# The place of the doubled tile turn, of ScalarE's row copies and of the fifth block product in an expert layer

## What was changed

Tiles 0 and 1 of the next expert are turned in an expert's first step, tiles 2, 3 and 4 in the three steps after it. The gathers that fetch the rows are issued earlier to suit. Among the seven products the fifth goes ahead of the sixth. On ScalarE, `p1_copy` of the second step stands ahead of the row copies of tiles 1 to 4, of which 1 and 2 follow it directly and 3 and 4 come behind the first part's high half; and in three of four steps the copy of the weight sums stands ahead of the turned tile's. At the end of the stage the first turn for the dense network stands behind all rows.

```diff
@@ -289,7 +289,7 @@
         NEXT_AT = {FS1 + 1 + t: t for t in range(PT)}
         PRODUCTS = {1: (0, 0), 2: (1, 1), 3: (6, 2), 4: (2, 6), 5: (3, 3), 6: (4, 4), 7: (5, 5)}
         KEPT_TILES = range(UT[0], PT)
-        PRODUCT_ORDER = (1, 2, 6, 5, 7, 4, 3)
+        PRODUCT_ORDER = (1, 2, 5, 6, 7, 4, 3)
         chunks = [("w1", 0), ("w1", 1), ("w2", 0)]
         for q in range(Q):
             chunks += [(kind, n) for kind, n in (("w2", q + 1), ("w1", q + 2)) if n < Q]
@@ -341,7 +341,7 @@
 
         def turned_by(q):
 
-            return min((E - 1) * PT, PT * expert_of(q) + q % QE)
+            return min((E - 1) * PT, PT * expert_of(q) + (q % QE + 1 if q % QE else 0))
 
         def second_steps(q):
 
@@ -936,6 +936,10 @@
                 wait(pe, part_lo, 4 * q)
                 product(q, 1, 0)
                 product(q, 2, 2)
+                if q == 0:
+                    pe.wait_ge(ex["h_lo"], 2 * FS1)
+                pe.wait_ge(next_read, turned_by(q))
+                product(q, 5, 1)
                 if q > 0:
                     pe.wait_ge(w_lo, chunk_no["w2", q - 1] + 1)
                 if q == 0:
@@ -945,8 +949,6 @@
                 product(q, 6, 0)
                 if q == 0:
                     second_layer(ex, 0, 2 * FS1 - 1, FS1, body_steps(ex), ex_tiles)
-                pe.wait_ge(next_read, turned_by(q))
-                product(q, 5, 1)
                 add(2 if q <= QL else 1)
                 pe.wait_ge(middle_summed, 3 * q + 1)
                 product(q, 7, 0)
@@ -958,11 +960,11 @@
                 add(1)
                 if e < E - 1:
                     pe.wait_ge(part_lo, 4 * q + 2)
-                    turn_next(PT * e + p, 1)
+                    turn_next(turned_by(q), 1)
                 add(len(rows))
-                if e < E - 1 and p == QE - 1:
-                    pe.wait_ge(next_read, PT * e + p + 1)
-                    turn_next(PT * e + PT - 1, 1)
+                if e < E - 1 and p == 0:
+                    pe.wait_ge(next_read, PT * e + 1)
+                    turn_next(PT * e + 1, 1)
 
             def last_steps():
 
@@ -973,11 +975,9 @@
                         add_rows(Q - 1, f, t)
                 for t in KEPT_TILES:
                     for m in range(QL, Q):
-                        if t == PT - 1 and m == Q - 1:
-                            turn_tile(ml, 0, 0)
                         for f in range(2):
                             add_rows(m, f, t)
-                for t in range(1, EARLY):
+                for t in range(EARLY):
                     turn_tile(ml, t, t)
 
             def last_rows(i, fs, nsteps):
@@ -1321,18 +1321,21 @@
             def step(q):
 
                 e, p = expert_of(q), q % QE
-                if p == 1 and e > 1:
-                    for t in KEPT_TILES:
-                        copy_rows(e - 1, t)
                 act.wait_ge(product_done, products_to(1, q))
                 wait(act, part_summed, 4 * q - 3)
                 wait(act, middle_summed, 3 * q - 2)
                 act.activation(p1_copy, banks[0][:, 0:XC], ACT.Copy).then_inc(p1_copied, 1)
+                if p == 1 and e > 1:
+                    for t in range(1, UT[0]):
+                        copy_rows(e - 1, t)
                 if q < 2:
                     act.wait_ge(ex["y_used"], 2 * FS1)
                 elif q < QL + 2:
                     act.wait_ge(rows_summed, 2 * PT * (q - 1))
                 part_high(q, 0)
+                if p == 1 and e > 1:
+                    for t in KEPT_TILES:
+                        copy_rows(e - 1, t)
                 if q + 1 < Q:
                     weights_hi("w2", q + 1)
                 part_high(q, 1)
@@ -1340,19 +1343,20 @@
                     first_weights_hi(q + 2)
                 part_high(q, 2)
                 part_high(q, 3)
+                if q + 2 < Q and p < QE - 1:
+                    weight_sums_hi(q + 2)
                 if e < E - 1:
-                    next_own_hi(PT * e + p, 1)
-                    next_sums_hi(PT * e + p)
-                if q + 2 < Q:
+                    next_own_hi(turned_by(q), 1)
+                    next_sums_hi(turned_by(q))
+                if q + 2 < Q and p == QE - 1:
                     weight_sums_hi(q + 2)
-                if e < E - 1 and p == QE - 1:
-                    next_own_hi(PT * e + PT - 1, 1)
-                    next_sums_hi(PT * e + PT - 1)
                 if p == 0 and e > 1:
-                    for t in range(UT[0]):
-                        copy_rows(e - 1, t)
+                    copy_rows(e - 1, 0)
                 if q == 0:
                     store_unit(ex, 0, 1, FS1, body_steps(ex), ex_tiles)
+                if e < E - 1 and p == 0:
+                    next_own_hi(PT * e + 1, 1)
+                    next_sums_hi(PT * e + 1)
                 for n in {Q - 2: (0,), Q - 1: (1, 2)}.get(q, ()):
                     weights_hi("in", n)
 
@@ -1360,10 +1364,9 @@
 
                 for t in range(UT[0]):
                     copy_last_rows(t)
-                copy_last_rows(UT[0])
-                tile_hi(ml, 0, 0, 0)
-                copy_last_rows(UT[0] + 1)
-                for t in range(1, EARLY):
+                for t in KEPT_TILES:
+                    copy_last_rows(t)
+                for t in range(EARLY):
                     tile_hi(ml, t, t, 0)
 
             for ph in (ex, ml):
@@ -1799,9 +1802,9 @@
                 part_low(q, 2)
                 part_low(q, 3)
                 if e < E - 1:
-                    next_parts(PT * e + p, 1)
-                    if p == QE - 1:
-                        next_parts(PT * e + PT - 1, 1)
+                    next_parts(turned_by(q), 1)
+                    if p == 0:
+                        next_parts(PT * e + 1, 1)
 
             def general_dve():
                 overfull = dve.value_load(over_flag[0:1, 0:1], min_val=0, max_val=1)
@@ -1973,18 +1976,22 @@
             pool.wait_ge(idx_ready, 1)
             for t in range(UT[0], PT):
                 gather_x(0, t)
+            for t in range(UT[0]):
+                gather_x(1, t)
             weight_sums(0)
             first_weights_lo(0)
-            for t in range(PT):
+            for t in KEPT_TILES:
                 gather_x(1, t)
             weight_sums(1)
             first_weights_lo(1)
             weights_lo("w2", 0)
+            for t in range(2):
+                gather_x(2, t)
             for q in range(Q):
                 e, p = expert_of(q), q % QE
-                if e < E - 1:
-                    for t in ((0, 1), (2,), (3, 4), ())[p]:
-                        gather_x(e + 1, t)
+                for n, t in (((1, 2), (1, 3)), ((1, 4),), ((2, 0), (2, 1)), ())[p]:
+                    if e + n < E:
+                        gather_x(e + n, t)
                 if q + 1 < Q:
                     weights_lo("w2", q + 1)
                 if q + 2 < Q:
```

## The computation

```python
def _moe_ref(x, w_gate, w_noise, noise, w1, w2):   # N, D, E, F = 2304, 512, 8, 1024
    ...                                            # top2, top2_w: two experts of each token, their weights
    for e in range(E):
        for k in range(2):
            mask = top2[:, k] == e
            if not mask.any():
                continue
            h = np.maximum(x[mask] @ w1[e], 0.0)
            out[mask] += top2_w[mask, k, None] * (h @ w2[e])
    return out.astype(np.float32)
```

## Where the time went without the edit

| what | value |
|---|---|
| median of 3 runs | 1320.49 us (1318.39 to 1325.23) |
| the profiled execution's own time | 1324.07 us |
| span of its profile | 1322.3 us |
| mean granted TensorE clock | 0.972 of full speed |
| TensorE busy | 1235.7 us (93%) |
| VectorE busy | 777.0 us (59%) |
| GpSimd busy | 707.3 us (53%) |
| ScalarE busy | 593.1 us (45%) |
| the chain that ended last | TensorE 74%, ScalarE 8%, GpSimd 7%, VectorE 5% |

### Its profile

One profiled execution on the slowest core, in us unless ns is written; L12 is line 12 of the kernel. 1 busy time (PEld: TensorE's weight loads), 2 busy tenths in 40 slices (PEclk: granted clock), 3 DMA queues, 4 the chain that ended last, 5 costly groups with the idle time before them and its releaser, 6 DMA issues.

```text
span 1322.3 us, 20438 instructions
## 1 busy us (share of the span) xinstructions
PE 1235.7 (93%) x7498; PEld 1121.9 (85%) x7498; DVE 777.0 (59%) x1660; ACT 593.1 (45%) x1142; POOL 707.3 (53%) x579
## 2 busy tenths in 40 slices
PE   6999999999979888989898989898999999999998
PEld 6999999998867778888787878787898999999997
DVE  7888888888775455454545455444745545444443
ACT  6877777777732444444444444432321112111211
POOL 8999989989613477666666767655721101000000
PEclk9999999999988899989899999998999999999999
DMA  6544444545220332323232323335521102000000
GB/s 187 150 118 136 122 136 123 149 130 146 83 77 17 121 111 95 116 93 127 81 128 81 127 80 128 120 96 168 159 73 49 37 12 72 17 0 24 16 0 24
DMA packets 85292, 123.24 MB, mean 93 GB/s; under 512 B 11984, under 2 KB 49360, under 8 KB 85200
## 3 DMA queue, kind: packets, MB, share of 16 engines
q1 hardware_dynamic: 71680, 87.69, 23.3%
q0 software_dynamic: 6080, 19.93, 4.8%
q10 hardware_dynamic: 7440, 14.42, 3.0%
HBM read 82.43 MB, written 19.92 MB: 77 GB/s over the span
## 4 chain that ended last, share of the span: by engine, by line
PE 74%; ACT 8%; POOL 7%; DVE 5%; issue 4%; DMA 1%; ACTq 1%; DVEq 0%; POOLq 0%
PE h_ps L870 17%; PE h_ps L905 10%; PE o_acc L715 5%; PE y_ps L893 5%; PE y_ps L895 5%; PE y_ps L894 5%; PE y_ps L916 4%; PE y_ps L917 4%; PE y_ps L918 4%; POOL probs_lo L1916 3%; PE t_ps L905 3%; PE ring L666 2%; PE ring L679 2%; PE ring L680 2%; PE ring L667 2%
## 5 line engine op out<-in xcount | busy, mean ns | idle before, releaser
L870 PE MATMUL h_ps<-arena,region_a 128*128 128x384 f32 (+1 forms) x1536 | 254.0, 316 | 3.7 <-DVE arena L1705 3.7
L870 PEld LDWEIGHTS h_ps<-arena,region_a 128*128 128x128 f32 x1536 | 240.2, 191 | 11.4 <-DVE arena L1705 4.2
L1916 POOL TENSOR_TENSOR probs_lo<-probs,probs_hi 128x576 fp32r<-128x576 f32 x160 | 226.7, 1426 | 40.6 <-ACT probs_hi L1136 40.4
L1245 ACT ACTIVATE arena<-arena_words 128x384 fp32r<-128x384 f32 (+1 forms) x112 | 53.7, 479 | 289.0 <-DVE arena_words L1726 289.0
L1723 DVE TENSOR_SCALAR arena_words<-h_ps,alpha_sb 128x384 f32<-128x384 f32 (+1 forms) x112 | 62.7, 560 | 175.1 <-PE h_ps L870 174.4
L1498 DVE SCALAR_TENSOR_TENSOR probs<-ring,threshold,probs 128x576 f32<-128x576 f32 x160 | 130.5, 815 | 39.9 <-ACT probs L1128 38.7
L1128 ACT ACTIVATE probs<-ring 128x576 f32<-128x576 f32 x160 | 103.6, 647 | 67.7 <-PE ring L680 66.8
L1477 DVE TENSOR_REDUCE neg_max<-ring 128x1 f32<-128x576 f32 (+1 forms) x160 | 119.4, 748 | 9.5 <-PE ring L667 9.1
L1872 POOL TENSOR_TENSOR arena<-stage,arena 128x1024 fp32r<-128x1024 f32 x36 | 86.6, 2405 | 60.3 <-ACT arena L1074 44.7
L916 PE MATMUL y_ps<-arena,region_a 128*128 128x512 f32 x270 | 112.0, 415 | 0.3 <-DVE region_a L1774 0.3
L893 PE MATMUL y_ps<-arena 128*128 128x512 f32 x276 | 109.5, 397 | 0.0
(11 more groups left out here) (319 smaller groups left out, 2896.2 us busy)
## 6 DMA issues: line engine op xcount, KB each, us to landing
stage<-in_moe_w SPq DMA_DIRECT2D x56, 512.0 KB, 3.6
qk_parts<-qk_parts SPq DMA_DIRECT2D x120, 160.0 KB, 2.6
qk_raw<-in_qk SPq DMA_DIRECT2D x32, 320.0 KB, 3.3
expert_rows<-rows_out ACTq DMA_DIRECT2D x7, 768.0 KB, 3.7
v_nat<-in_v SPq DMA_DIRECT2D x16, 320.0 KB, 3.1
early<-in_moe_w SPq DMA_DIRECT2D x16, 256.0 KB, 4.4
x_rows<-stage SPq DMA_DIRECT2D x16, 256.0 KB, 2.9
stage<-in_moe_w_in SPq DMA_DIRECT2D x8, 512.0 KB, 3.5
```

The lines of the kernel that those rows point to most:

```text
L870: mm = pe.matmul(h_ps[:, c % 2, 0:width], wt, x[kind][:, cc, :], start=(n == 0), stop=(n == 3 * C - 1))
L1916: pool.tensor_tensor(probs_lo[:, m % 4, :], probs[:, m % 4, :], probs_hi[:, m % 4, :].bitcast(F32), ALU.subtract).then_inc(lo_done, 1)
```

## Expected

The prediction took TensorE to bound the expert stage. Savings of 17 and 6 us less 2.5 us lost made about 20 us, so 1301 us, taken as 1302 us, between 1293 and 1313.

## Timing with the edit

Faster: a run takes 2.7% less time than it did.

The changed kernel takes 1286.01 us (median of four runs, 1281.8 to 1291.75), the kernel before 1322.86 us (1318.39 to 1325.82): a ratio of 0.9727, with a 95% interval of 0.9677 to 0.9777. It is about 37 us faster, not 20. The profiled execution took 1285.24 us for a span of 1283.5 us.

The account below looks back on a forecast made before the run.

Parts of the forecast that it names:

- 17 + 6 - 2.5 = 20 us: Expert stage: 17 us saved before first products, 6 us at the second stop, 2.5 us lost in the first expert.
- The stop before an expert's first product: After the fourth pair's double turn: about 0.7 of 3.54 us stays, 2.8 us saved six times, 17 us.
- the releaser named by the view: Stop before an expert's first product: GpSimd's subtraction cannot release it; the wait is on the last tile's parts.
- The new waits around an expert's second step: With the double turn just before: 0.8 us waiting for the second turn and 0.8 us before the fifth product.
- the other stop: Before the sixth product of the second pair: 2.37 us idle behind ScalarE's row copies; the first expert has no old stop.
- the 2.3 us: Last expert's second stop: 2.3 us saved, since nothing is turned there.
- The 6 us forecast for this stop: Second stop: about 0.8 us saved in each of five experts and 2.3 us in the last.
- The first expert, forecast to lose 2.5 us: It has no old second stop and loses about 1.5 us, plus about 1 us from the fifth product's place.
- The fifth product's earlier place: First expert: the fifth product, now ahead of the old layer's last step, loses about 1 us more.
- The gathers, forecast free: The moved gathers have a pair of steps or more to land and cost nothing.
- The end of the stage: The later turn at the end of the expert stage moves under 1 us.

Follow-up runs that it names:

- the three other partial kernels: Kernel before with the double turn moved alone, 1308.24 us; with row copies and product order moved alone, 1298.02 us; changed kernel with old product order, 1290.26 us.

## Looking back

### Why the prediction was wrong

The main cause of the gain is that two stops of TensorE in an expert became short, the one before the next expert's first product and the one before the sixth product of the second step, and that such stops had cost twice: once as idle time and once more in the matmuls behind them, at a lower clock. (Seven of the eight experts run in the changed steps, numbered 1 to 7 here.) Five whole experts went from 320.51 to 285.68 us, 34.8 us less, where the whole kernel gained about 37: 21.1 us is idle time that went, and 13.7 us is the same matmuls running faster, because the mean granted clock rose from 0.94 to 1.00. With the old waits kept at their full length and only filled with spare matmuls, the clock was 1.00 as well, and the five experts took 15.3 us less.

- **The step that failed: the saving was put equal to the waits that go (17 + 6 - 2.5 = 20 us).** It had no term for the clock. The waits themselves came out: over the whole stage, from its first product to the dense network's, TensorE's idle time fell by 19.8 us, in part by luck, as the points below show. But its busy time for the same matmuls fell by 13.9 us as well, and the prediction put this at nothing. The profile before held it: the granted clock was 0.94 over five experts, and behind one expert's stops TensorE was busy without a gap for 5 us at 0.54 and most of 5 us at 0.66, where a matmul of 512 columns took 0.63 us in place of 0.40. The Trainium skill says of this clock, in "TensorE: Matmul & The Clock Gate", Part 1, that "the default state is throttled, and activity releases the throttle"; this trace agrees, with 0.54 behind a stop of 3.54 us, and so does the run with spare matmuls, with 1.00 once the stop was filled with work; but two of the six stops of about 3.5 us in the kernel before left the clock at 1.00.
- **The stop before an expert's first product, forecast to fall from 3.54 to 0.7 us: right.** It fell to 0.6 us, and the chain from the turn to the finished parts has kept its 3.89 us. It was also right that the releaser named by the view was not the one: GpSimd's subtraction was no longer named, and the stop went with the second turn.
- **The new waits around an expert's second step, forecast at 0.8 us before the second turn and 0.8 us before the fifth product: somewhat high.** They are 0.4 and 0.73 us.
- **Which experts have the other stop, before the sixth product of the second step: wrong.** The forecast gave it to experts 2 to 7, because the row copies are there from the second expert on. It was in experts 1 to 6. In the last expert, where no tile is turned, the sixth product had no stop at all, so nothing of the 2.3 us was to be had there; the first expert did have one, of 1.97 us. The 6 us forecast for this stop came out by luck: experts 2 to 6 saved 1.3 us of waiting each in place of 0.8, 6.5 us in all, and the last expert nothing.
- **The first expert, forecast to lose 2.5 us: right in size, and in part by luck.** From its first product to the next expert's it took 60.6 us before and 60.2 after; without the stop that ends this stretch, before the next expert's first product (3.49 and 0.61 us), which the forecast counted apart, it lost 2.4 us. The fifth product's earlier place cost 0.9 us, as forecast (the stop before the seventh product grew from 0.58 to 1.45 us). The rest came otherwise: stops of 1.97 and 1.23 us went, and a long one came before the second turn, which the timeline of the kernel after shows:

```profile
466.57 1.06 ACT L1096 ACTIVATE arena<-arena_words 128x1024 fp32r<-128x1024 f32 x1 [0.88 <-POOL arena_words L1892]
467.53 0.26 ACT L1107 ACTIVATE region_a_words<-h_ps 128x128 f32<-128x128 f32 x1
...
469.59 0.28 DVE L1765 TENSOR_TENSOR region_a<-h_ps,region_a 128x128 fp32r<-128x128 f32 x1
...
469.93 1.12 PE L846 MATMUL h_ps<-ident,rows_in 128*128 128x128 f32 x4 [4.80 <-DVE region_a L1765]
470.70 1.95 PE L905 MATMUL h_ps<-arena 128*128 128x320 f32 x6
```

  ScalarE starts the turned tile (L1107) only at 467.53 us, because the copy of the weight sums (L1096) now stands ahead of it, and in this first step GpSimd's sums come late: 0.88 us of waiting and about 1 us of copying. With the double turn moved alone, and that copy behind the tile, this stop was 2.88 us. Behind the 4.80 us the next six matmuls of a product took 1.95 us in place of 1.12: the lower clock again.
- **The gathers, forecast free: right.** TensorE waits for no gather in the expert stage of the kernel after.
- **The end of the stage, forecast to move under 1 us: slightly off.** The last expert, up to the dense network's first product, takes 70.9 us against 69.3. That the later turn costs this is not shown: with the row copies and the product order moved alone, and this turn in its old place, it took 71.3 us. The dense network takes 413.4 us in both.

About 5 us of the difference between the two traces lie before the first product of these experts (458.4 against 453.3 us). They are not shown to be the change's doing: with the old order and the old gathers, and spare matmuls only, that product started at 453.7 us, and in the three other partial kernels at 452.9 to 453.8 us. What made the trace of the kernel before late there stays open; that kernel's times spread over 15 us in seven runs. The dense network, too, whose code is the same in all, took 413.4 to 421.4 us in the six traces, so differences of several us between whole kernels need not come from what was changed.

### What to carry to other kernels

Price a stop of TensorE, where it is the busiest engine, by the stretch behind it as well as by its length: take the granted clock of the few microseconds after it, and the durations of the same matmul there and elsewhere. In this kernel 21.1 us of idle time that went took 13.7 us of slow matmuls with it. When a serial chain has to sit somewhere, put it where one unit of it fits behind other work; here one turned tile needed 3.9 us and had about 3 us of rows behind it, so two turns at the end left 3.5 us open and one left 0.6 us.

### What the runs showed of the hardware

In the kernel before, the stops of 1.97 to 2.66 us before the sixth product were followed by the lower clock level (granted clock 0.50) in all six experts, for between 3 and 4 us each; it began 0.3 to 1.4 us after TensorE had started again. In the changed kernel the stops of 0.4 to 0.8 us left the clock at 1.00, and so did one of 1.33 us in the kernel with spare matmuls.

The stops of 3.5 us did not act alike. In the kernel before, the six matmuls behind them took 1.94 us in two experts, at 0.50 for over 5 us; in two others the clock fell 0.8 and 1.3 us after the restart, for over 3 us; in two it did not fall at all. With the row copies and the product order moved alone, the clock fell behind all six, in three at once and in three 1.4 to 1.5 us after the restart, each time for over 3 us. Behind the stops of 4.3 to 4.6 us of the kernel with the double turn moved alone it was at 0.50 at once in all five experts. Stops of one length thus cost differently from expert to expert. This may be part of why the kernel before spreads over 15 us and the changed kernel over 10, but no run here tests that.
